# Group sums of the first batch on TensorE from rows of tokens, and band blocks over 352 tokens

## The diff under test

- Queries and keys of the first batch are loaded once with tokens on partitions (5 blocks of up to 128 tokens, 256 bytes for each row of a head; the first three blocks of queries from ScalarE's queue). The dense blocks are turned from them, and TensorE makes the sums of four by a product with a matrix of ones (`four_sums`), which ScalarE scales and places (`place_sums`). The loads by groups, the sums on VectorE and GpSimd and the turning of them are gone for queries and keys of batch 0; the values stay.
- The dense part covers 352 tokens in 6 blocks in place of 288 in 5. The 64 tokens more go to the front of the second tile (`dense_extra`, `extra_up`). Sub-chunk 1 on VectorE has 7 tokens in each partition and head in place of 9, and its loads are shorter. It begins behind the last `dense_add`.
- Half of the first batch's group scores come ahead of the first hidden matmuls, some of them in accumulators of their own; the other half behind them.
- The first 6 turns' low parts of weights are all made by GpSimd. TensorE does 48 turns of the identity at the start, which nothing reads.

```diff
+DTOK = 352
+EXTRA = DTOK - SEQ // NSUB
+LEFT = (SEQ - DTOK) // NCHUNK
 UNIT = 5
...
-BLOCKS, BSTEP1, BQ = 5, 57, 60
+BLOCKS, BSTEP1, BQ = 6, 58, 62
 BK = BQ + 2 * HALO
 BKEY0 = [0] + [BSTEP1 * i - HALO for i in range(1, BLOCKS)]
-DTOK = NS // 3
-DKEY = NS + HALO
+DKEY = DTOK + HALO
+
+NATURAL = -(-SEQ // P)
+DNAT = -(-DKEY // P)
 MASKED = -1.0e9
+
+WARM = 48
 HSTEP = SEQ * HD
 BSTEP = HEADS * HSTEP
...
 def vector_sums(b, n):
 
-    return (b == 0 and 3 <= n < 6) or (b == 1 and n < 6)
+    return b == 1 and n < 6
+
+
+def loads_of(b):
+
+    return range(NLOAD) if b else range(6, NLOAD)
 
 
 def low_maker(f, half):
 
-    return ("POOL", "POOL", "POOL", "PE")[(f + half) % 4]
+    return ("POOL", "POOL", "POOL", "PE")[(f + half) % 4] if turn_of(f, half) >= 6 else "POOL"
+
+
+def turn_of(f, half):
...
+    o.add("PE", 5.0, (0, 0), ("warm",), [("identity",)])
+
+
+    o.add("SP", 1.7, (0, 0, 0, 0), ("load_dense_keys", 0), kbytes=860)
+    o.add("ACT", 1.7, (0, 0), ("load_dense_queries", 0))
+    o.add("SP", 1.2, (0, 0, 0, 1), ("load_dense_keys", 1), kbytes=800)
+    o.add("SP", 3.6, (0, 0, 0, 2), ("load_dense_values",), kbytes=1000)
+    o.add("SP", 1.2, (0, 0, 0, 4), ("load_dense_queries", 1), kbytes=400)
+    o.add("POOL", 1.0, (0, 0, 1), ("fours",))
     o.add("POOL", 3.0, (0, 1), ("dense_mask",))
+
+    for t, h, loads in ((1, 0, ("load_dense_keys", 1)), (0, 0, ("load_dense_keys", 0)), (1, 1, ("load_dense_keys", 1)),
+                        (0, 1, ("load_dense_queries", 1))):
+        after = [loads, ("fours",)] + ([("weigh", 0, NPAIR - 1)] if (t, h) == (0, 1) else [])
+        shared = ("four_sums", t, h) not in OWN_BANK
+        o.add("PE", 2.0 if t else 2.4, (0, 0, 0), ("four_sums", t, h), after, fills=shared)
+        o.add("ACT", 0.7 if t else 0.35, (1, 0, 4), ("place_sums", t, h), [("four_sums", t, h)],
+              empties=("four_sums", t, h) if shared else None)
     for a in range(NPAIR):
-        o.add("PE", 1.0, (0, 0, 30 + 0), ("dense_turn", a), [("load_dense_keys",), ("load_dense_queries",), ("identity",)]
+        o.add("PE", 0.8, (0, 0, -9 + 0), ("dense_turn", a), [("load_dense_keys", 0), ("identity",)]
               + ([("dense_keys", a - 1), ("dense_queries", a - 1)] if a else []))
         ring = [("dense_scores", a - 2)] if a > 1 else []
-        o.add("DVE", 0.5, (0, 0, 30 + 0), ("dense_keys", a), [("dense_turn", a)] + ring)
-        o.add("ACT", 0.8, (1, 0, 30 + 0), ("dense_queries", a), [("dense_turn", a)] + ring)
-        o.add("PE", 1.5, (0, 0, 30 + 1), ("dense_scores", a), [("dense_keys", a), ("dense_queries", a)]
+        o.add("DVE", 0.55, (0, 0, -9 + 0), ("dense_keys", a), [("dense_turn", a)] + ring)
+        o.add("ACT", 0.95, (1, 0, -9 + 0), ("dense_queries", a), [("dense_turn", a)] + ring)
+        o.add("PE", 1.5, (0, 0, -9 + 1), ("dense_scores", a), [("dense_keys", a), ("dense_queries", a)]
               + ([("dense_max", a - 2), ("dense_place", a - 2)] if a > 1 else []))
-        o.add("DVE", 1.75, (0, 0, 30 + 1), ("dense_max", a), [("dense_scores", a), ("dense_mask",)]
+        o.add("DVE", 2.0, (0, 0, -9 + 1), ("dense_max", a), [("dense_scores", a), ("dense_mask",)]
               + ([("dense_probs", a - 2)] if a > 1 else []))
-        o.add("ACT", 0.5, (1, 0, 30 + 1), ("dense_exp", a), [("dense_max", a)])
-        o.add("DVE", 1.2, (0, 0, 30 + 2), ("dense_norm", a), [("dense_exp", a)])
-        o.add("PE", 0.7, (0, 0, 30 + 2), ("dense_probs", a), [("dense_norm", a)] + ([("dense_place", a - 1)] if a else []))
-        o.add("ACT", 0.8, (1, 0, 30 + 2), ("dense_place", a), [("dense_probs", a)]
+        o.add("ACT", 0.5, (1, 0, -9 + 1), ("dense_exp", a), [("dense_max", a)])
+        o.add("DVE", 1.4, (0, 0, -9 + 2), ("dense_norm", a), [("dense_exp", a)])
+        o.add("PE", 0.85, (0, 0, -9 + 2), ("dense_probs", a), [("dense_norm", a)] + ([("dense_place", a - 1)] if a else []))
+        o.add("ACT", 0.85, (1, 0, -9 + 2), ("dense_place", a), [("dense_probs", a)]
               + ([("dense_values", a - 2)] if a > 1 else []))
-        o.add("PE", 2.4, (0, 0, 30 + 3), ("dense_values", a), [("dense_place", a), ("load_dense_values",)]
-              + {1: [("dense_keys", 3)], 2: [("dense_queries", 3)], 3: [("dense_add", 0)]}.get(a, []))
+        o.add("PE", 1.0, (0, 0, -9 + 3), ("dense_values", a), [("dense_place", a), ("load_dense_values",)]
+              + {0: [("place_sums", 1, 0)], 1: [("score_exp", 0, 2)], 2: [("score_exp", 0, 3)], 3: [("dense_add", 0), ("dense_extra", 0)]}.get(a, []))
+        o.add("DVE", 0.24, (0, 0, -9 + 3), ("dense_extra", a), [("dense_values", a)])
...
             hp, qh = score_of(b, i)
 
-            after = [("place_columns", b, 5)] + ([("turn_probs", b, i - SCORES)] if i >= SCORES else [])
-            if b == 0 and qh:
-                after.append(("dense_add", NPAIR - 1))
-            o.add("PE", 0.3, (0, b, 6 + 2 * i), ("scores", b, i), after, lead(b), fills=True)
+            after = [("turn_probs", b, i - SCORES)] if i >= SCORES else []
+            if b:
+                after.append(("place_columns", b, 5))
+            else:
+                after += [("place_sums", 1, hp // 2), ("place_sums", 0, qh)] + ([("hidden1", 0, 0)] if qh else [])
+                after += {2: [("dense_keys", 3)], 3: [("dense_queries", 3)]}.get(i, [])
...
+        for a, (h2, t0, nt) in enumerate(units(s)):
             o.add("DVE", add(nt * BAND * HD), (1, s, a), ("key_products", s, a),
-                  [("load_queries", s), ("load_keys", s)] + ([("score_inverse", 0, NPAIR - 1)] if s == 1 else []),
+                  [("load_queries", s), ("load_keys", s)] + ([("dense_add", NPAIR - 1)] if s == 1 else []),
                   takes="prod")
...
+    def natural(t, i):
+
+        rows = min(P, SEQ - i * P)
+        return (dqry, dkey)[t][0:rows, i, :, :] if i < DNAT else (nqry, nkey)[t][0:rows, i - DNAT, :, :]
+
+    def load_natural(e, t, blocks, s_there):
+        for i in blocks:
+            rows = min(P, SEQ - i * P)
+            e.dma_start(natural(t, i), dram((q, k)[t], i * P * HD, [[HD, rows], [HSTEP, HEADS], [1, HD]])
+                        ).then_inc(s_there, 16)
+
...
             elif kind == "load_dense_keys":
-
-                for j in range(3):
-                    sp.dma_start(dkey[0:DTOK, j, :, :], dram(k, j * HD, [[3 * HD, DTOK], [HSTEP, HEADS], [1, HD]])
-                                 ).then_inc(s_dkey, 16)
-                sp.dma_start(dkey[DTOK:DTOK + 1, :, :, :], dram(k, NS * HD, [[HD, 3], [HSTEP, HEADS], [1, HD]])
-                             ).then_inc(s_dkey, 16)
+                later, = key
+                load_natural(sp, 1, range(DNAT, NATURAL) if later else range(DNAT), s_nkey if later else s_dkey)
 
             elif kind == "load_dense_queries":
-                for j in range(3):
-                    sp.dma_start(dqry[0:DTOK, j, :, :], dram(q, j * HD, [[3 * HD, DTOK], [HSTEP, HEADS], [1, HD]])
-                                 ).then_inc(s_dqry, 16)
...
-                ve.tensor_copy(dkT[:, a % 2, :].rearrange("p (t j) -> p j t", j=3),
-                               hid[:, 0, 0:DKEY].rearrange("p (j t) -> p j t", j=3)).then_inc(s_dkT, 1)
+                ve.tensor_copy(dkT[:, a % 2, :], hid[:, 0, 0:DKEY]).then_inc(s_dkT, 1)
...
+            elif kind == "dense_extra":
+                a, = key
+                ve.wait_ge(s_dout, a + 1)
+                ve.tensor_copy(xraw[:, 1, a, 0:EXTRA], dense_out(a)[:, NS:DTOK]).then_inc(s_extra, 1)
+
+            elif kind == "extra_up":
+
+                ve.wait_ge(s_extra, NPAIR)
+                for n in (2 * NPAIR - 2, 2 * NPAIR - 1):
+                    rw, mw = bank("weigh", 0, n)
+                    ve.wait_ge(s_free[rw], mw)
+                x = xraw[:, 1, :, 0:EXTRA].rearrange("p a (g t) -> p a g t", t=GROUP)
+                uv = over(up[:, 0:1, HG:HG + 1], [[GROUPS, NPAIR], [1, EXTRA // GROUP], [0, GROUP]])
+                ve.tensor_tensor(x, x, uv, ALU.add).then_inc(s_exup, 1)
 
...
-            if kind == "constants":
+            if kind == "load_dense_queries":
+                load_natural(sc, 0, range(DNAT), s_dqry)
+
...
+            elif kind == "place_sums":
+                t, h = key
+                r, m = bank("four_sums", t, h)
+                sc.wait_ge(s_full[r], m)
+                if t == 0:
+                    sc.activation(qT[:, :, h * HG:(h + 1) * HG], banks[r][:, 0:NPAIR * HG].rearrange(
+                        "p (a n) -> p a n", n=HG), ACT.Copy, scale=HD ** -0.5 / GROUP / GROUP).then_inc(s_free[r], 1)
+                    continue
+                if h == 0:
+                    sc.wait_ge(s_kzero, 1)
+                for h2 in range(2):
+                    rows = slice(h2 * HD, (h2 + 1) * HD)
+                    sc.activation(kT[rows, 2 * h:2 * h + 2, h2, :], banks[r][rows, 0:2 * GROUPS].rearrange(
+                        "p (a n) -> p a n", n=GROUPS), ACT.Copy).then_inc(s_free[r] if h2 else s_half0, 1)
 
             elif kind == "dense_exp":
...
```

(181 more changed lines are left out.)

153 lines of the change are left out of this document (87 added, 66 removed).

## What the kernel has to compute

```python
def _attn_ref(q, k, v):
    q_d = q.reshape(B, H, Sd, factor, D).mean(axis=3)      # factor 4, also k_d, v_d
    out_up = np.repeat(sm_attn(q_d, k_d, v_d), factor, axis=2)
    mask = np.abs(pos[:, None] - pos[None, :]) < factor
    scores = np.where(mask, scale * np.matmul(q, k.transpose(0, 1, 3, 2)), -1000000000.0)
    ...
    return (out_up + np.matmul(softmax(scores), v)).astype(np.float32)

x = attn_out.transpose(0, 2, 1, 3).reshape(B * S, H * D)
h = x @ w_in;   x = (s * np.maximum(h, 0.0) ** 2 + b) @ w_out
h = x @ w_in;   return (h - np.tanh(h)) @ w_out
```

## Where the time went without the edit

| what | value |
|---|---|
| time, median of 3 runs | 942.15 us (941.44 to 942.53) |
| the profiled execution | 940.56 us, span 938.5 us |
| TensorE matmul busy | 897.9 us, 96% of the span |
| VectorE, ScalarE, GpSimd busy | 522.8, 432.0, 319.3 us |
| mean granted TensorE clock | 0.987 |
| chain that ended last | PE 76%, DVE 12%, issue 3%, ACT 3%, DMA 3% |

### Profiler output for the unedited kernel

How to read it: one execution, slowest core, us unless ns; L and a number is a source line. 1 busy time by engine, 2 the same in 40 slices (tenths; PEclk the granted TensorE clock), 3 DMA queues, 4 the chain that set the end, 5 groups by cost and what they waited for, 6 DMA issues and landing times.

```text
span 938.5 us, 15072 instructions
## 1 busy us (share of the span) xinstructions
PE 897.9 (96%) x5763; PEld 836.5 (89%) x5763; DVE 522.8 (56%) x641; ACT 432.0 (46%) x1096; POOL 319.3 (34%) x298
## 2 busy tenths in 40 slices
PE   5798999998999899999999999999999999999997
PEld 4576899998999899999999999999999999999996
DVE  4779979999898999982002452332322323322321
ACT  3777485555655575536546642322322323222221
POOL 6678867997369942533222100000000000000000
PEclk9798999999999999999999999999999999999999
DMA  8992242443334331002113600100200200100101
GB/s 227 264 285 78 75 110 68 111 106 96 68 102 114 105 69 43 27 1 94 34 38 132 227 14 1 56 13 1 68 1 1 68 1 0 35 1 1 34 1 34
DMA packets 41785, 65.81 MB, mean 70 GB/s; under 512 B 10932, under 2 KB 22770, under 8 KB 41714
## 3 DMA queue, kind: packets, MB, share of 16 engines
q1 hardware_dynamic: 40466, 63.28, 24.5%
q10 hardware_dynamic: 1248, 1.57, 0.6%
HBM read 55.40 MB, written 9.44 MB: 69 GB/s over the span
## 4 chain that ended last, share of the span: by engine, by line
PE 76%; DVE 12%; issue 3%; ACT 3%; DMA 3%; SPq 2%; DVEq 0%; ACTq 0%
PE acc L1606 21%; PE hid L1588 21%; PE hid L1549 16%; PE acc L1569 15%; DVE prod L1058 3%; DMA wb_raw<-in_moe_w_out_dram 3%; DVE prod L1066 2%; DVE prod L1071 2%; DVE oloc L1076 1%; PE pa L1488 1%; DVE sc L997 1%; ACT pc L1250 1%; PE pa L1516 1%; SPq L748 1%; DVE own L1008 1%
## 5 line engine op out<-in xcount | busy, mean ns | idle before, releaser
L887 POOL TENSOR_TENSOR gl<-relu,gh 128x288 fp32r<-128x288 f32 x128 | 133.0, 1041 | 179.1 <-PE acc L1569 141.4
L1569 PE MATMUL acc<-gh,wbh 128*128 128x288 f32 (+1 forms) x512 | 155.9, 305 | 0.2 <-ACT ystage L1347 0.2
L1549 PE MATMUL hid<-xh,wah 128*128 128x288 f32 x512 | 154.7, 304 | 1.1 <-POOL wal L873 1.1
L1143 DVE TENSOR_TENSOR gdif<-hid,tanh 128x384 f32<-128x384 f32 x96 | 53.5, 557 | 182.8 <-ACT tanh L1370 182.8
L1569 PE MATMUL acc<-gl,wbh 128*128 128x288 f32 (+1 forms) x512 | 152.0, 297 | 0.0
L1569 PE MATMUL acc<-gh,wbl 128*128 128x288 f32 (+1 forms) x512 | 151.8, 296 | 0.0
L1549 PE MATMUL hid<-xh,wal 128*128 128x288 f32 x512 | 150.4, 295 | 0.0
L1549 PE MATMUL hid<-xl,wah 128*128 128x288 f32 x512 | 146.8, 294 | 0.0
L1370 ACT ACTIVATE tanh<-hid 128x384 f32<-128x384 f32 x96 | 47.2, 491 | 186.9 <-PE hid L1588 186.9
L1588 PE MATMUL hid<-x2h,wah 128*128 128x384 f32 x384 | 129.0, 336 | 0.8 <-DVE gdif L1143 0.8
L1588 PE MATMUL hid<-x2h,wal 128*128 128x384 f32 x384 | 129.0, 336 | 0.0
(11 more groups left out here) (133 smaller groups left out, 1591.5 us busy)
## 6 DMA issues: line engine op xcount, KB each, us to landing
wa_raw<-in_moe_w_in_dram SPq DMA_DIRECT2D x8, 1024.0 KB, 8.6
wb_raw<-in_moe_w_out_dram SPq DMA_DIRECT2D x8, 1024.0 KB, 11.4
kl<-in_k_dram SPq DMA_DIRECT2D x27, 240.0 KB
vl<-in_v_dram SPq DMA_DIRECT2D x27, 240.0 KB
x2T<-ystage SPq DMA_DIRECT2D x8, 576.0 KB, 3.1
x2raw<-x2T SPq DMA_DIRECT2D x6, 768.0 KB, 4.5
own<-in_q_dram SPq DMA_DIRECT2D x11, 384.0 KB
ql<-in_q_dram SPq DMA_DIRECT2D x28, 144.0 KB, 3.7
```

Of the source, the lines that this page charges most:

```text
L887: g.tensor_tensor(out=gl[:, turn % LRING1, 0:NS], in0=relu[:, f % 2, :], in1=gh[:, turn % GRING1, 0:NS].bitcast(F32), op=ALU.subtract).the ...
L1143: ve.tensor_tensor(gdif[:, f % 2, :], hid[:, f % 2, 0:N2], tanh[:, f % 2, :], ALU.subtract).then_inc(s_dif, 1)
L1549: one = pe.matmul(dst, w[:, d, cols], x[:, j % XRING, d, :], start=i == 0, stop=i == len(products) - 1)
L1569: one = pe.matmul(acc[:, d, n], w[:, f, cols], g[:, turn % ring, n], start=(f == 0 and p == 0), stop=(f == FT - 1 and p == 2))
```

## Timing with the edit

New time over old: 1.016, so slower.

The changed kernel takes 958.0 us (median of 4 runs, 952.7 to 961.3); the kernel before takes 942.3 us beside it (median of 4, 941.4 to 942.5). The ratio is 1.016, with a 95% interval of 1.012 to 1.021: slower, where 934.5 us was forecast.

The account below looks back on a forecast made before the run. TensorE, busy for 96% of the span, was to end earlier by what the first layer's start and the wait for the second tile give up: 7 to 8 us in sum, so 934.5 us, range 928.5 to 941.5 us.

Parts of the forecast that it names:

- the first hidden matmul 6 to 8 us earlier, at 43 to 45 us: Start of the first layer on TensorE: from 50.86 us to 43 to 45 us, the last dense addition at 40 to 43.
- the first hidden matmul wait for the band part's last addition: In front of the first layer: that addition ends at 48.2 us on VectorE, behind sub-chunk 1's units, begun at 38.63 us.
- The loads up to there become no quicker.: Loads ahead of the first hidden matmul: bytes saved go into more rows of 256 bytes, so no time is gained.
- The second limit: VectorE's work for the second tile: 9.1 us less, begun 2 to 3 us later, so ready 7 to 8 us earlier.
- The way to the other side: Front part holds the first layer at 51 us or later, TensorE idles some 4 us: 946 us; chance of slower 0.11.

## Afterwards

### Why the prediction was wrong

**The main cause.** TensorE had to make the sums of four in front of the first layer: 88 short passes, 20.7 us, all of them at half of its clock (granted 0.50, 1.2 GHz), between 18.5 and 35.5 and from 60.8 to 67.1 us, where the turning that they replace had taken 4.9 us. They stand in one row with the band part's steps and delay them all; VectorE stood 12.1 us for scores behind them. The first hidden matmul of the first layer moved from 50.7 to 67.0 us, and the rest of the program takes the same 888 to 889 us from there on, so the kernel took 958.0 us in place of 942.3. With the sums cut to three products for each of the four blocks, every wait kept, it took 949.1 us: 8.9 of the 15.7 us.

**The step that failed: the first hidden matmul 6 to 8 us earlier, at 43 to 45 us.** It came at 67.0 us. The forecast counted what left the way (three group sums, all turning of them, VectorE's units of sub-chunk 1 between the band part's additions) and put at nothing what TensorE got in exchange, although the diff names every product of it; the planner's own costs for the four blocks, 2.0 and 2.4 us each, add up to 8.8 us, and they measured 20.7. A price was at hand in the trace of the kernel before, whose band products have 66 moving columns (timeline of TensorE):

```profile
13.05 2.29 PE L1447 MATMUL acc<-dkT,dqT 128*128 128x66 f32 x10
```

That is 0.23 us for a pass; the 88 passes of the sums came to 20.7 us, 0.235 us for one. The weight loads were under way for nearly all of that time, 19.8 of the 20.7 us, at 322 to 334 ns each. With 128 columns moving in place of up to 32, and the clock still at half, the passes took only 16 to 22% longer (5.46 in place of 4.72 us for 20, 7.57 in place of 6.18 us for 24).

**What held the first layer before was read wrongly too.** The forecast has the first hidden matmul wait for the band part's last addition. The chain that ended last of the kernel before comes to it through weights:

```profile
25.76 17.72 DMA wb_raw<-in_moe_w_out_dram
43.51 0.63 ACT wbh L1207
...
46.47 2.04 PE pa L1416 x2
48.52 0.43 PE pa L1417
48.94 1.68 PE pa L1416 x2
50.86 1.59 PE hid L1549 x12
```

The weights landed at 43.5 us, ScalarE converted them, and TensorE made low parts of them (L1416, L1417) up to the first hidden matmul. The last addition had ended at 48.2 us, and its tile was converted at 48.7 us, 2 us before that matmul. So moving VectorE's units away was worth some 2 us there by this reading (an estimate from these rows), unless weights and low parts came earlier too. The change did take TensorE's low parts away, but it issued the weights later.

**The clock.** The forecast has no term for it. Windows of the kernel before read a granted clock of 1.00 from the start to 36 us, but its weight loads of 128 columns say otherwise, and show that this stretch was slow before the change too. Weight loads of the kernel before, from 14 to 26 us and from 26 to 36 us (line, operation, count, busy us, mean ns of one, idle before):

```profile
L1447 PEld LDWEIGHTS acc<-dkT,dqT 128*128 128x128 f32 x16 | 3.7, 333 | 0.0
```

```profile
L1447 PEld LDWEIGHTS acc<-dkT,dqT 128*128 128x128 f32 x20 | 2.5, 191 | 0.4 <-issue 0.3
```

The kernel before came to full speed at about 26 us, behind turning and group scores, and made 7 of its 12 band steps there (scores, probabilities and values of four pairs of heads); from 37 to 50 us it was at 0.50 again. The changed kernel was at 0.50 from 13 to 47 us and again from 51 to 71. The Trainium skill, page "TensorE: Matmul & The Clock Gate", section "Part 1: The HAM clock gate (the 'warmup' mystery)", says that throttled is the default state and activity releases it; the loads of 333 ns up to 26 us, in front of any recorded fall, agree with the first half of that. What the clock is worth, by runs: with the same number of products but 128 columns moving, the clock was back at 29 us and the kernel took 953.2 us; with 62 turns at the start in place of 48, the first of the four blocks of sums ran at full clock (2.7 us in place of 4.7 us for 20 passes) and it took 953.7 us. Each is 4 to 5 us by the medians, which the spread of the changed kernel's own runs (952.7 to 961.3 us) does not leave clear; the first hidden matmul came 6.1 and 4.8 us earlier in the two. The 48 turns themselves cost and gave little: without them 959.5 us.

**"The loads up to there become no quicker."** This came true, and was worse than that: TensorE began on the first keys and queries at 10.45 us, before at 10.30, but the first weights were issued at 26.4 us in place of 20.5 and converted at 40.3 in place of 31.8 us. The six loads of values, of 68 rows, held SyncE's queue for 12.5 us, at some 70 GB/s; five loads of 66 rows had held it for 7.3 us before. This was a second floor hidden under the first. Loads cut into 64 and 4 rows changed nothing while the sums were in place (958.9 us), and gave 3.8 us once the sums were cut (949.1 to 945.3 us), because then ScalarE, in its fixed order, stood 10.2 us before those weights with an exponential of the band part behind them.

**The second limit: a sub-chunk on VectorE that is 9.1 us cheaper and begins 2 to 3 us later, and so a second tile ready 7 to 8 us earlier.** The work did shrink. Windows of the time from the first unit to the last addition of the sub-chunk, before and after (length, then busy and count of TensorE's matmuls, its weight loads, VectorE, ScalarE, GpSimd; granted clock, share of the transfer engines, GB/s):

```profile
38.60:115.50 76.90, 64.93 (x443) 55.93 (x440) 71.12 (x69) 52.39 (x138) 63.80 (x42) 0.88 0.61 166
```

```profile
61.60:137.00 75.40, 66.42 (x419) 58.69 (x419) 63.90 (x73) 50.86 (x140) 55.13 (x39) 0.89 0.38 97
```

VectorE is busy for 7.2 us less, but the stretch is only 1.5 us shorter: it stands 5.5 us for group scores that TensorE makes behind the first hidden matmuls, and 2.6 us for the weighing of the groups' values. The second tile was ready at 137.0 us, 70.0 us behind the first hidden matmul, where it was 64.7 us before; it was to come at about 108 us. The sub-chunk began 23 us later, since it now stands behind the last addition, which ended at 61.7 us in place of 48.2.

**The way to the other side** was named in part: the band part paced by ScalarE's copies and loads of short rows, all low parts on GpSimd, the first layer at 51 us or later, 946 us. It lacked the sums, and was 12 us short. The low parts were no part of it: in front of the first hidden matmul TensorE waits for GpSimd only once, 1.6 us for the identity at the start.

**What stays open.** With cut sums and cut loads the kernel is still 0.3% slower than before; the trace shows 4.8 us of wait for the weights left, and the sixth block in every band step, but no run took these away. How the 8.9 us of the sums divide into clock and number of products is known only by the runs with 128 columns and with 62 turns, which each changed the clock in one part of the stretch; the cut sums changed both. At the 0.134 us for a pass of the block that ran at full clock, 88 passes would still be 11.8 us (an estimate). What sets the clock's fall and rise in these stretches stays open.

### What to carry to other kernels

When work goes from an idle engine to TensorE, price the passes at the place where they will stand: number times the duration of a short pass in that stretch, at the clock that durations there show, and ask whether anything overlaps them. A product with few moving columns cost nearly as much here as one with many. Behind the floor that a trace shows there may be a second (here a late load in front of a fixed order): only the two changes together show it.

### What the runs showed of the hardware

- The granted clock reads 1.00 until the first fall is recorded. In the kernel without turns at the start it reads 1.00 up to 50 us, while 24 passes of the sums at 25.8 us take 5.18 us there, and 5.18 us at a recorded 0.50 in the changed kernel. Durations of one shape, early and late, tell the true one.
- A load's rate hung on its number of rows. Six loads of 68 rows: a third of the transfer engines busy, 72 GB/s, 2.1 us of the queue for each; the five of 66 rows before took 1.5 us each. Transfers of the changed kernel from 12 to 19 us, with only these loads under way (packets, bytes, mean rate):

```profile
DMA packets 1924, 0.51 MB, mean 72 GB/s; under 512 B 1923, under 2 KB 1923, under 8 KB 1923
```

  With the same bytes as 64 and 4 rows, the six blocks took 8.1 us of the queue in place of 12.5, 1.4 us each. The Trainium skill, page "DMA: Bandwidth & Descriptors", section "Why a DMA increments its semaphore by 16 and not by 1", says that a transfer uses the largest number of engines up to 16 that divides its outermost size. By that rule 68 rows use 4 engines, 66 rows 11 and 64 rows 16; the share of 0.32 that was busy is near the first of these, 0.25.
- Full clock can be lost while TensorE is busy: with 62 turns at the start its records fill all of 14 to 22 us, with band products and sums, and the granted clock went from 1.00 to 0.50 at 19 us.
